# The first expert slot: the expert most chosen by the first batch, run while the last tokens are routed

### Which function is being tuned?

```python
# attention, 2 batches x 8 heads, 768 tokens, 64 wide, masked by hash buckets of 6 bits
attn = softmax(where(q_bucket == k_bucket, q @ k.T / 8, -1e9))
x = (attn @ v)                                   # 1536 tokens x 512
# mixture of experts, 8 experts, 2 per token
noisy = x @ w_gate + log1p(exp(x @ w_noise)) * noise
top2, top2_w = two largest of noisy, softmax over the two
for e in range(8):                               # rows that chose e, in either place
    out[rows] += top2_w * (relu(x[rows] @ w1[e]) @ w2[e])     # 512 -> 1024 -> 512
# dense part: 512 -> 2048 -> rational function -> 512
h = out @ w_in
result = (a0 + a1*h + a2*h*h + a3*h*h*h) / (1 + |b0*h| + |b1|*h*h + 1e-6) @ w_out
```

### Which lines change?

The first batch's routing is done one pair earlier. From its choices the kernel counts on the chip how often each expert was chosen and swaps the most chosen expert with expert 0 in an order `perm`; all loads of expert weights read the expert from it through a register. The weights of the first expert are loaded and split only after that, late in the attention. Slot 0 takes the first 128 rows of that expert as the first batch alone placed them, and its up and down products are issued among the last steps of the attention and the routing of the last tokens; the one-hot gathering is gone. Slot 1's hidden rows are turned by TensorE, into other banks. The work on `y_places` and the late weights stands later in VectorE's order.

```diff
@@ VectorE: order of the experts
+            def choose_first():
+                dve.wait_ge(route_const, 12)
+                link(dve.tensor_copy(top0_f[:], top_i[:, 0:T, 0:2].rearrange("p t k -> p k t")))
...
+                dve.tensor_tensor(sel0[:], oh0[:, 0], oh0[:, 1], ALU.add).then_inc(chosen0, 1)
+            def most_held():
+                dve.wait_ge(counted, 1)
+                dve.tensor_reduce(held[:], ps_m[:, 0:T * E].rearrange("p (t e) -> p e t", e=E), AX.X, ALU.add).then_inc(count_read, 1)
+                dve.wait_ge(count_read, 1)
+                link(dve.max(held8[:], held[:]))
+                link(dve.max_index(held_i[:], held8[:], held[:]))
+                link(dve.tensor_copy(most[:], held_i[:, 0:1]))
+            def set_order():
...
+                dve.tensor_copy(perm_i[:], perm_f[0:1, :]).then_inc(order_set, 1)
@@ VectorE: points of the attention
+                if at == (PAIRS - 4, 1, 2):
+                    logits(0, 3)
+                if at == (PAIRS - 3, 0, 2):
+                    logits(3, 6)
+                if at == (PAIRS - 3, 1, 2):
+                    add_noise(0)
+                    best(0)
+                if at == (PAIRS - 3, 4, 2):
+                    which(0)
+                if at == (PAIRS - 3, 5, 2):
+                    choose_first()
                 if at == (PAIRS - 2, 0, 2):
-                    logits(0, 3)
+                    most_held()
                 if at == (PAIRS - 2, 1, 2):
-                    logits(3, 6)
-                if at == (PAIRS - 2, 3, 2):
-                    add_noise(0)
-                if at == (PAIRS - 2, 4, 0):
-                    best(0)
-                if at == (PAIRS - 2, 4, 2):
-                    which(0)
+                    set_order()
...
+                if at == (PAIRS - 1, T - 1, 0):
+                    turn_first()
...
+            def turn_first():
+                dve.wait_ge(tile_split, (PAIRS - 1) * NTILES)
+                dve.wait_ge(xg_loaded[0], 16 * Q)
+                dve.transpose(chunks(x0_t[:]), quads(xg[:, 0, :])).then_inc(x_turned, 1)
@@ SyncE
-            for g in range(Q):
-                quad = slice(g * (P // Q), (g + 1) * (P // Q))
-                sp.dma_start(x0_rows[quad, :], x_slots[P + g * (P // Q):P + (g + 1) * (P // Q), :]).then_inc(xg_loaded[0], 16)
+            sp.wait_ge(order_set, 1)
+            most_e = sp.value_load(perm_i[0:1, 0:1], min_val=0, max_val=E - 1)
+            for n in range(CHUNKS):
+                if n == 2:
+                    sp.wait_ge(tile_split, (PAIRS - 1) * NTILES)
+                elif n > 0:
+                    sp.wait_ge(split_done, 1 if n == 1 else n - 1)
+                if n == 6:
+                    sp.wait_ge(scattered, 16 * 2 * T)
+                    for g in range(Q):
+                        quad_load(sp, 0, P, g)
+                src = expert_chunk(most_e, n)
...
@@ GpSimd
+                        if n == PAIRS - 2 and r == 1:
+                            first_cast()
+                        if n == PAIRS - 2 and r >= 2:
+                            first_split(r - 2)
...
             for g, (t0, t1) in enumerate(GROUPS):
+                if g == 0:
+                    first_split(2)
+                    first_split(3)
                 pool.wait_ge(pos_ready, g + 1)
-                if g == 0:
-                    pool.wait_ge(first_zeroed, 16)
                 for i in range(t0, t1):
-                    if g == 0 and i < LOADED:
-                        pool.wait_ge(x_done, (PAIRS - 1) * T + i - 2)
-                    if i == LOADED:
-                        pool.wait_ge(xg_loaded[0], 16 * Q)
                     for kk in range(2):
                         pool.indirect_dma_start(x_slots, bass.IndirectOffsetOnAxis(ap=pos_i[:, kk, i:i + 1], axis=0),
+                if g == 0:
+                    first_split(4)
+                    first_split(5)
+                    first_split(6)
+                    pool.wait_ge(xT_hi, 1)
+                    pool.tensor_tensor(xT[:, 0, 1, :], x0_t[:], xT[:, 0, 0, :].bitcast(F), ALU.subtract).then_inc(xT_ready, 1)
+                    first_split(7)
@@ TensorE: end of the last pair
                     turn_o(n, T - 3, last)
+                    pe.wait_ge(exp_done[0], PAIRS * T)
+                    up(0, 0, range(1))
                     turn_p(n, par, T - 1, 0, False)
                     turn_p(n, par, T - 1, 1, False, ps_s[1])
...
                     turn_o(n, T - 1, last)
-                    for i in range(LOADED, NT - 3):
-                        first_rows(i)
-                    keep_clock(1)
+                    up(0, 0, range(1, DC))
                     ranks(3)
-                    for i in range(NT - 3, NT):
-                        first_rows(i)
-                    keep_clock(3)
-                    pe.wait_ge(x0_summed, 1)
-                    for c in range(DC):
-                        mm = pe.transpose(x0_bank[:, c * P:c * P + P], x0_sum[:, c * P:c * P + P], ident[:])
-                    mm.then_inc(x_turned, 1)
+                    turn_h(0)
+                    first_down()
                     keep_clock(3)
@@ TensorE: slots
-            up(0, 0)
-            keep_clock(3)
-            pe.wait_ge(tables_ready, 1)
                 if isinstance(i, int) and i == 1:
-                    turn_h(0)
-                    keep_clock(3)
-                up(i, par)
+                    up(1, par)
+                    pe.wait_ge(tables_ready, 1)
+                    return
                 if isinstance(i, int) and i == 2:
-                    turn_late()
+                    up(2, par, range(DC // 2))
+                    turn_h(1)
+                    up(2, par, range(DC // 2, DC))
+                else:
+                    up(i, par)
```

More of the change, by code:

```diff
@@ L49 @@
 SURE = (SLOTS - LATE) * P
-LOADED = GROUPS[0][1] - 1
 APART = 2.0 ** 33
@@ L124, in fused_kernel @@
     region_t = small("region_t", [P, E, NT], F)
-    first_row = small("first_row", [P, P], F)
+    perm_f = small("perm_f", [P, E], F)
+    perm_i = small("perm_i", [1, E], I32)
+    second_row = small("second_row", [1, 1], I32)
     region = small("region", [P, E], F)
@@ L163, in fused_kernel @@
     late_T = at("late_T", 193 * KB, [P, TB, LATE, P], F)
+    c = [136 * KB + NT * 2 * E * 4]
+    ez, sp_sb = [small(z, [P, NT, E], F) for z in ("ez", "sp")]
+    top = small("top", [P, NT, 8], F)
+    top_f = small("top_f", [P, 2, NT], F)
+    assert c[0] <= 138 * KB, c[0]
+    noisy = ez
+    c = [126 * KB + 512]
+    top_i = small("top_i", [P, NT, 8], U32)
+    oh0 = small("oh0", [P, 2, T, E], F)
+    sel0 = small("sel0", [P, T, E], BF)
+    top0_f = small("top0_f", [P, 2, T], F)
+    held, held8, held_a, held_b = [small(z, [P, E], F) for z in ("held", "held8", "held_a", "held_b")]
+    held_i = small("held_i", [P, 8], U32)
+    most = small("most", [P, 1], F)
+    assert c[0] <= 128 * KB, c[0]
     c = [168 * KB]
-    ez, sp_sb, noisy = [small(z, [P, NT, E], F) for z in ("ez", "sp", "noisy")]
     oh, prod = [small(z, [P, 2, NT, E], F) for z in ("oh", "prod")]
-    top = small("top", [P, NT, 8], F)
-    top_i = small("top_i", [P, NT, 8], U32)
-    top_f = small("top_f", [P, 2, NT], F)
     sel = small("sel", [P, NT, E], BF)
@@ L354, in out_chunk, with first_ring, first_count @@
         return w_out_v[n]
[L357 to L362, removed]
+    def first_ring(n):
+        return 0 if n < 2 else (n + 1) % 2
+    def first_count(n):
+        return len([m for m in range(n + 1) if first_ring(m) == first_ring(n)])
     def of_chunk(buf, part, n):
@@ L394, in o_bank @@
     def o_bank(last, t):
-        return ps_s[0] if last and t == T - 1 else ps_o
+        return ps_t if last and t == T - 1 else ps_o
     rank = ps_m[:, 0:(NT + 1) * E].rearrange("p (t e) -> p t e", e=E)
@@ L449, in turned_by_pe, with h_bank, first_expert @@
     def turned_by_pe(i):
-        return isinstance(i, int) and i in (0, SLOTS - 1)
+        return isinstance(i, int) and i in (0, 1, SLOTS - 1)
+    def h_bank(i):
+        return ps_t if isinstance(i, int) and i == 1 else ps_s[0]
+    def first_expert(i):
+        return isinstance(i, int) and i < 2
     def move_of(a, g):
@@ L557, in _ @@
                 quad_load(sp, 1, row, g)
+            sp.wait_ge(rows_ready, 1)
+            row = sp.value_load(slot_row[0:1, 2:3], min_val=0, max_val=E * REGION - P)
             sp.wait_ge(x_turned, 1)
+            for g in range(1, Q, 2):
+                quad_load(sp, 0, row, g)
+            sp.wait_ge(x_turned, 2)
             with sp.Fori(1, E) as e:
-                stream(e, lambda n: expert_chunk(e, n))
+                real = sp.value_load(perm_i[0:1, bass.ds(e, 1)], min_val=0, max_val=E - 1)
+                stream(e, lambda n: expert_chunk(real, n))
             stream(E, in_chunk)
@@ L672, in make_turn_w, with first_cast @@
                                    nought[:].rearrange("p (a d) -> p a d", a=1).to_broadcast([P, DC, P]), ALU.add).then_inc(turn_w_ready, 1)
```

(187 more changed lines are left out.)

216 lines of the change are left out of this document (84 added, 132 removed).

### Where does the old version spend its time?

The page is one execution under the profiler, slowest core; times in us unless marked ns, Lnnn a source line. Parts: engine busy times, 40 slices in busy tenths (PEclk is TensorE's granted clock), DMA queues, the critical chain, the costliest instruction groups (busy, mean ns, idle before and its releaser), DMA issues.

```text
span 917.8 us, 17844 instructions
## 1 busy us (share of the span) xinstructions
PE 891.6 (97%) x5360; PEld 768.8 (84%) x5361; DVE 716.7 (78%) x1508; ACT 550.9 (60%) x1093; POOL 453.8 (49%) x365
## 2 busy tenths in 40 slices
PE   5999999999999899999999999999999999999998
PEld 4888888888885788888888888888899999999997
DVE  7899988999888677766777777763899788787776
ACT  4788788778661444334444344332777877877775
POOL 5733442343544656556654446516676653653221
PEclk9899999999999999999999999999999999999999
DMA  7884454453235978978879697828420200200000
GB/s 180 218 243 121 129 142 118 129 147 83 93 139 204 296 249 277 324 242 260 282 248 284 212 282 239 274 81 261 129 70 24 81 24 0 80 23 1 35 1 34
DMA packets 85213, 143.61 MB, mean 156 GB/s; under 512 B 12578, under 2 KB 44578, under 8 KB 84642
## 3 DMA queue, kind: packets, MB, share of 16 engines
q1 hardware_dynamic: 44240, 72.45, 26.6%
q0 software_dynamic: 19328, 54.53, 18.4%
q10 hardware_dynamic: 21586, 15.87, 6.2%
HBM read 122.90 MB, written 19.92 MB: 156 GB/s over the span
## 4 chain that ended last, share of the span: by engine, by line
PE 70%; DVE 16%; issue 4%; POOL 3%; ACT 3%; DMA 3%; ACTq 1%; POOLq 0%; DVEq 0%
PE ps_s L1272 17%; PE ps_o L1298 17%; PE ps_s L1368 13%; PE ps_t L1353 7%; DVE mx L1499 5%; PE ps_m L1353 3%; PE ps_s L1353 3%; PE ps_t L1125 3%; PE ps_o L1138 2%; DVE qm L1489 2%; DVE tile_t L1476 2%; PE ps_s L1116 1%; PE ps_s L1117 1%; DVE km L1492 1%; ACT prob L859 1%
## 5 line engine op out<-in xcount | busy, mean ns | idle before, releaser
L629 POOL TENSOR_TENSOR w_r<-raw,w_r 128x1024 f32 (+1 forms) x72 | 171.7, 2399 | 116.3 <-DMA raw<-in_moe_w 52.5
L1272 PE MATMUL ps_s<-w_r,xT 128*128 (+1 forms) x744 | 174.0, 389 | 2.8 <-DVE xT L1671 2.7
L1298 PE MATMUL ps_o<-w_r,hT 128*128 x720 | 168.6, 389 | 0.8 <-DVE hT L1754 0.8
L1272 PEld LDWEIGHTS ps_s<-w_r,xT 128*128 128x128 f32 x744 | 139.5, 188 | 32.8 <-issue 4.0
L1298 PEld LDWEIGHTS ps_o<-w_r,hT 128*128 128x128 f32 x720 | 135.0, 188 | 29.1 <-issue 1.3
L1742 DVE TENSOR_SCALAR h_sb<-ps_s 32x256 f32<-32x256 f32 x232 | 98.5, 425 | 73.0 <-PE ps_s L1272 70.3
L955 ACT ACTIVATE h_sb<-ps_s 32x256 f32<-32x256 f32 x232 | 86.8, 374 | 111.8 <-PE ps_s L1272 109.4
L1368 PE MATMUL ps_s<-w_r,g_r 128*128 128x512 f32 x549 | 137.4, 395 | 2.1 <-DVE g_r L1858 2.1
L790 POOL TENSOR_TENSOR m<-q,g_r 128x384 f32<-128x384 f32 x64 | 66.4, 1037 | 112.6 <-DVE g_r L1846 112.4
L1368 PEld LDWEIGHTS ps_s<-w_r,g_r 128*128 128x128 f32 x549 | 101.5, 188 | 21.3 <-issue 2.7
L859 ACT ACTIVATE prob<-ps_s,nb,sc 128x768 f32<-128x768 f32 x96 | 95.2, 992 | 14.9 <-DVE nb L1504 14.0
(11 more groups left out here) (281 smaller groups left out, 1566.9 us busy)
## 6 DMA issues: line engine op xcount, KB each, us to landing
w_r<-in_moe_w POOLq DMA_DIRECT2D x32, 1024.0 KB, 8.6
raw<-in_moe_w SPq DMA_DIRECT2D x56, 512.0 KB, 4.0
q_in<-in_q SPq DMA_DIRECT2D x56, 176.0 KB, 3.5
k_in<-in_k SPq DMA_DIRECT2D x56, 176.0 KB, 3.5
y_slots<-y_sb ACTq DMA_DIRECT2D x31, 256.0 KB, 3.9
xg<-x_slots ACTq DMA_DIRECT2D x118, 64.0 KB, 4.0
raw<-in_moe_w SPq DMA_DIRECT2D x16, 256.0 KB, 3.4
raw<-in_moe_w_in SPq DMA_DIRECT2D x8, 512.0 KB, 4.9
```

The source lines that it names most:

```text
L629: pool.tensor_tensor(of_chunk(buf, 1, n), raw[:, par, :], of_chunk(buf, 0, n).bitcast(F), ALU.subtract).then_inc(split_done, 1)
L1272: mm = pe.matmul(ps_s[0][:, o * 512:o * 512 + 512], xT[:, par, part, c * P:c * P + P], w_r[:, buf, wpart, col:col + 512], start=(c == 0 an ...
L1298: mm = pe.matmul(y_bank(i), hT_of(i)[:, half, c * P:c * P + P], w_r[:, buf, whalf, col:col + DM], start=(c == 0 and half == 0 and whalf == 0),
```

### How long did it take before?

| what | before |
|---|---|
| median of 3 runs (lowest, highest) | 921.27 us (920.37, 922.2) |
| the profiled execution | 919.36 us, span 917.8 us |
| TensorE busy | 891.6 us, 97% |
| VectorE busy | 716.7 us, 78% |
| ScalarE busy | 550.9 us, 60% |
| GpSimd busy | 453.8 us, 49% |
| chain that ended last | TensorE 70%, VectorE 16% |
| clock granted to TensorE | 0.996 of full |

### What happened to the run time?

New time over old: 1.0071, so slower.

The changed kernel takes 927.14 us (median of 20 runs, 921.49 to 933.97) beside 920.84 us (median of 20, 917.57 to 924.85) for the kernel before: ratio 1.0071, 95% interval 1.0055 to 1.0087. It is slower by some 6 us; 918 us had been forecast. The profiled execution took 922.64 us with a span of 921.0 us, so it is one of the better ones of its kernel.

The account below looks back on a forecast made before the run. Once the slots run, TensorE was taken to bound the kernel, one slot every 10.88 us. The terms, -6.4 + 4.2 = -2.2 us, with some room for later stalls, gave 918.0 us, range 912.5 to 923.

Parts of the forecast that it names:

- Slot 0's down product and some filler leave the path: Before slot 1: 5.4 us of down product and perhaps 1 us of filler leave TensorE's path, -6.4 us.
- If slot 1 starts when it did: Condition of the gain: slot 1, waiting for the last scattered rows, starts as before; its expert number was read at 295.2 us.
- VectorE gets eleven small instructions: In the busy attention: counting and choosing the expert adds some eleven small VectorE instructions, about 2 us.
- The up product's first quarter ahead of the last turns: At the attention's end: a quarter of slot 0's up product delays the last routing and scatters, 1.4 us.
- TensorE turns slot 1's activations: At slot 1: TensorE now turns the activations itself, adding about 0.8 us.
- The strongest way to the other side: Last attention step: VectorE and TensorE wait for slot 0's rows, 4 to 6 us, giving 923 us; chance of slower 0.23.
- The total: Whole kernel: -6.4 + 4.2 = -2.2 us, with some room for later stalls, say 918.0 us.

### Why was the prediction wrong?

The main cause: the change gathers the eight 2.4 us GpSimd splits of the first expert's weights, which the kernel before spread over the attention at about one per pair of heads, into its last two pairs. There VectorE's sums and products of a few SBUF elements that fall beside a split last until it ends: 2.19, 2.35 and 2.20 us in place of 0.16 to 0.17 us. With the splits cut to 8 columns (most of that expert's low half left out) and all else as changed, the kernel took 921.14 us in place of 927.14 us, and the attention's last output turn ended at 278.5 us in place of 285.9 us; it had ended at 275.9 us in the kernel before. The second cause is of the same kind: the late weights (VectorE's weights for adding up the results of the last two slots), moved into slot 2, run beside the splits of the second expert. With those put ahead of the splits, and the work on the places of the results with them, the changed kernel took 923.3 us.

Point by point, with the step of the prediction first:

- *Slot 0's down product and some filler leave the path, 6.4 us.* The mechanism was right and the size near. With the splits small, no detour, the clock kept up and the late weights early, the kernel took 915.62 us beside 920.80 us of the kernel before in the same session, 5.2 us less, as a net of all terms; slot 2's up product then began at 301.95 us, and in the kernel before at 309.38 us.
- *If slot 1 starts when it did.* This condition of the sum failed. Slot 1's up product started at 304.02 us and not at 295.32 us, because the attention before it ended 10.05 us later.
- *VectorE gets eleven small instructions, about 2 us.* This is the term that was wrong, and not by the count. The moved routing cost 2.3 us up to the third step of the last pair but one (1.2 us of it a hold by another GpSimd product: 1.37 us for an instruction whose twin took 0.22 us), and with small splits the lag was back to 0.2 us two steps on, since the kernel before did the same routing there. What was left out is that VectorE's instructions can last as long as the GpSimd instruction beside them: the three holds exceed their due by about 6.2 us, a fourth by 1.2 us. Some of that vanished in waits that VectorE had anyway: the last of the three began 4.0 us later than in the kernel before (268.07 against 264.07 us) and added 2.0 us. The splits were counted only as a delay of the low half that TensorE would wait for.
- *The up product's first quarter ahead of the last turns, 1.4 us.* The term was too small: the quarter took 2.67 us behind 1.41 us of wait, at a granted clock of 0.80 in that stretch; with small splits 1.62 us behind 1.42 us. Yet with the whole up product put behind the last turns, and nothing else, the kernel took 927.01 us, no less than the changed kernel's 927.14 us; in its profiled execution a held late weight took the gain back, and whether that is so in general stays open.
- *TensorE turns slot 1's activations, 0.8 us.* This held: 0.79 us pass between the start of the turns and the next matmul (314.50 to 315.29 us).
- *The strongest way to the other side: slot 0's rows come back late, 923 us.* The side was right, the reason mostly not. VectorE turned those rows with no wait at 272.42 us; TensorE did wait for the low half, but 1.41 us and not 4 to 6 us.
- *The total, 918.0 us.* The terms add up to -2.2 us, which from 921.27 us gives 919.1 us; no term stands for the rest.
- Nothing in the sum spoke of TensorE's clock. TensorE waited 4.17 us before slot 1 and its up product then took 7.91 us, at granted clocks of 0.68 and 0.63 in those stretches, between the levels of 1.2 and 2.4 GHz; at 1.00 it takes 5.6 us. With 22 filler matmuls in that wait it took 5.63 us and the kernel 924.64 us, a gain of 2.5 us that its interval does not separate from none.

The single edits took off 6.0, 3.8, 2.5 and 0.1 us, 12.4 us in all; the four together took off 11.5 us. So the parts add up roughly: the last two are not clear of the noise, and the median of the kernel before moved by 0.8 us from one session to the next.

The row that could have warned stood in the trace before:

```profile
199.73 2.36 POOL L653 TENSOR_TENSOR w_r<-raw,w_r 128x1024 fp32r<-128x1024 f32 x1
...
201.66 0.45 DVE L1511 TENSOR_SCALAR den<-rs 128x2 f32<-128x2 f32 x1
```

A sum of 128x2 elements took 0.45 us at 201.66 us, to 202.11 us, beside a weight split that ended at 202.09 us; the same instruction took 0.16 us elsewhere. One split per pair seldom met such an instruction; eight in two pairs met several.

### What carries over to other kernels?

Before work is moved on GpSimd, look in the trace for VectorE instructions of the same shape with uneven durations, and at what GpSimd does beside the long ones: time lost that way is booked as busy time and shows in no list of waits. Long GpSimd instructions on SBUF belong beside VectorE work that the trace shows unheld (here the row maxima from PSUM), or into VectorE's idle stretches, and not beside a chain of small instructions that a softmax or a routing waits for. Where a gain rests on filling a wait, check that the end of the wait stays where it was, and keep TensorE at work in what is left of it.

### What did the runs show of the hardware?

- A held VectorE instruction can be passed over more than once: in the run with 22 filler matmuls a 128x16 product that began at 264.09 us, while GpSimd issued a scatter and ahead of two splits in a row from 264.55 to 269.23 us, lasted 5.18 us, to 269.27 us. In the run with late weights early a 128x4 cast lasted 4.77 us through two splits. In the changed kernel a sum that began within the first of two splits went on at the end of that one (2.19 us). Which of the two engines goes next when both wait was not tested.
- In the trace of the changed kernel some VectorE instructions are not held, within a split or elsewhere: all 96 row maxima from PSUM took 0.92 to 0.96 us, and all 48 reciprocals of 128x2 elements in SBUF 0.166 to 0.169 us, while the 48 sums of the same 128x2 shape took 0.13 to 2.35 us.
- After waits of 1.8 to 4.3 us TensorE's next 24 matmuls took 7.3 to 8.6 us in place of 5.6 us; after one of 1.13 us, with the splits small, they took 5.76 us. The length of the wait alone does not decide it: after 1.75 us in the kernel before, 24 matmuls took 5.74 us, and at the start of the dense part nine matmuls took their usual 2.30 us after 3.49 us (all four edits) and 4.18 us after 3.87 us (late weights early).
